# One block for setup and attention, with the row loads of two head pairs first

**Profile.** The page is one execution under the profiler, slowest core; times in us unless marked ns, Lnnn a source line. Parts: engine busy times, 40 slices in busy tenths (PEclk is TensorE's granted clock), DMA queues, the critical chain, the costliest instruction groups (busy, mean ns, idle before and its releaser), DMA issues.

```text
span 1044.2 us, 18844 instructions
## 1 busy us (share of the span) xinstructions
PE 965.2 (92%) x5357; PEld 818.0 (78%) x5358; DVE 619.0 (59%) x1644; ACT 391.5 (37%) x722; POOL 185.8 (18%) x259
## 2 busy tenths in 40 slices
PE   4999999999659999999999999639999999999994
PEld 3899999999547888888888888437888888888883
DVE  5766666666479888897896969694222225222231
ACT  3665565564162425333352433033222225222230
POOL 2273000000021111231221211012112112121110
PEclk9999999999669999999999999859999999999997
DMA  9898754720333333352452515014111115111110
GB/s 149 205 279 169 147 124 97 144 60 26 102 112 125 128 121 121 135 188 81 169 174 67 200 51 201 20 47 166 40 40 40 50 41 193 40 40 50 40 40 9
DMA packets 138521, 110.42 MB, mean 106 GB/s; under 512 B 101887, under 2 KB 114223, under 8 KB 138352
## 3 DMA queue, kind: packets, MB, share of 16 engines
q1 hardware_dynamic: 127440, 74.51, 27.0%
q0 software_dynamic: 11040, 35.42, 10.2%
HBM read 87.36 MB, written 23.33 MB: 106 GB/s over the span
## 4 chain that ended last, share of the span: by engine, by line
PE 88%; DVE 6%; issue 2%; DMA 1%; SPq 1%; DVEq 0%; ACT 0%; POOL 0%; POOLq 0%
PE PS L1135 29%; PE PS L1115 28%; PE PS L325 8%; PE PS L303 8%; PE PS L1123 4%; PE PS L313 4%; PE PS L1104 2%; PE PS L268 2%; PE PS L289 2%; PE PS L280 1%; DVE W L1243 1%; DMA k_rows<-in_k_dram 0%; SPq L56 0%; DMA xin<-attended,gather_rows 0%; DVE products L1254 0%
## 5 line engine op out<-in xcount | busy, mean ns | idle before, releaser
L1135 PE MATMUL PS<-W,hT_high 128*128 (+1 forms) x880 | 283.5, 404 | 3.9 <-DVE hT_low L1301 3.9
L1115 PE MATMUL PS<-W,xT_high 128*128 (+1 forms) x880 | 279.6, 399 | 6.2 <-DVE xT_low L1234 6.2
L1135 PEld LDWEIGHTS PS<-W,hT_high 128*128 128x128 f32 x880 | 162.9, 190 | 39.9 <-issue 4.3
L1115 PEld LDWEIGHTS PS<-W,xT_high 128*128 128x128 f32 x880 | 163.0, 190 | 38.8 <-DVE xT_low L1234 4.4
L1135 PE MATMUL PS<-W,hT_low 128*128 (+1 forms) x440 | 175.4, 399 | 0.0
L1115 PE MATMUL PS<-W,xT_low 128*128 (+1 forms) x440 | 173.6, 394 | 0.0
L1215 ACT ACTIVATE hT_high<-PS 128x512 fp32r<-128x512 f32 x110 | 59.8, 596 | 284.7 <-PE PS L1123 284.7
L1254 DVE CUSTOM_DVE_ANT_0 products<-y,gate_columns 128x512 f32<-128x512 f32 x236 | 148.8, 687 | 0.3 <-DVE logits_of_rows L1254 0.3
L1211 ACT ACTIVATE h<-PS 128x512 f32<-128x512 f32 x110 | 65.6, 597 | 176.3 <-PE PS L1115 176.3
L1262 DVE TENSOR_SCALAR y<-PS,gate 128x512 f32<-128x512 f32 x57 | 42.8, 751 | 146.4 <-PE PS L1135 142.9
L538 ACT ACTIVATE pbuf<-biased_scores,nmax 128x256 f32<-128x256 f32 (+1 forms) x192 | 87.3, 488 | 107.0 <-DVE nmax L425 105.5
(11 more groups left out here) (226 smaller groups left out, 1084.5 us busy)
## 6 DMA issues: line engine op xcount, KB each, us to landing
stage<-in_moe_w_dram SPq DMA_DIRECT2D x80, 512.0 KB, 4.7
mixed<-y POOLq DMA_DIRECT2D x30, 256.0 KB, 2.3
q_rows<-in_q_dram SPq DMA_DIRECT2D x32, 192.0 KB, 3.7
k_rows<-in_k_dram SPq DMA_DIRECT2D x32, 192.0 KB, 4.1
v_rows<-in_v_dram SPq DMA_DIRECT2D x32, 192.0 KB
attended<-x_rows SPq DMA_DIRECT2D x16, 384.0 KB, 3.3
v_before<-in_v_dram SPq DMA_DIRECT2D x32, 150.0 KB
stage<-in_moe_w_dram POOLq DMA_DIRECT2D x8, 512.0 KB, 9.3
```

The lines of the kernel that those rows point to most:

```text
L1115: last = pe.matmul(t.PS[:, f, :], lhs[:, c, :], t.W[:, bass.ds(w + part, 512)], start=c == 0 and n == 0, stop=c == KD - 1 and n == 2)
L1135: last = pe.matmul(t.PS[:, 2, :], lhs[:, c, :], t.W[:, bass.ds(off + (c * D + part), D)], start=c == 0 and n == 0, stop=c == KF - 1 and n ...
```

**Starting point.**

| what | value |
|---|---|
| time, median of 3 | 1046.15 us (1042.88 to 1047.5) |
| time of the profiled execution | 1046.11 us |
| its span | 1044.2 us |
| TensorE (PE) busy | 965.2 us, 92% |
| VectorE (DVE) busy | 619.0 us, 59% |
| ScalarE (ACT) busy | 391.5 us, 37% |
| GpSimd (POOL) busy | 185.8 us, 18% |
| q_rows, k_rows, v_rows: one transfer | 192 KB |
| v_before: one transfer | 150 KB |

**Task.**

```python
# attention: q, k, v are (4, 8, 768, 64) float32, n_global = 8, n_local = 96
rel = pos[:, None] - pos[None, :]
is_global = pos[None, :] < n_global
is_local = (rel >= 0) & (rel < n_local)
keep = is_global | is_local
dist = where(is_global & ~is_local, n_local, abs(rel))
scores = q @ k.T / sqrt(D) - slopes[h] * dist
scores = where(keep, scores, -1e9)
a = softmax(scores)                      # sum + 1e-9 below the line
x = (a @ v)  -> (3072, 512)

# twice, with E = 8, F = 1024; the second adds modality_bias[modality_id] to the logits
logits = x @ w_gate
e = argmax(logits); gate = softmax(logits)[e]
x = gate * (relu(x @ w1[e]) @ w2[e])
```

**Patch.** The setup block is dissolved; each engine's part of it now runs ahead of its part of attention, in the same block. SyncE begins with the q and k rows of pairs 0 and 1, then pair 0's v rows, then the rest of the batch. The small loads are issued by ScalarE. GpSimd makes the identity first, then the distance table (with a far value where a key lies behind the query), then the other constants. VectorE's chains are shorter. TensorE and ScalarE transpose and copy pair 0 before they read the flag, and TensorE waits for the constants, the small loads and the flag before its first score.

```diff
-def setup_block(nc, t, s, q, k, v, n_global, n_local, w_gate, w_gate2, mod_bias):
-    with nc.Block() as block:
-        @block.sync
-        def _(sp):
-            (par x2, wg x2, mbias are issued here)
-            load_pair(sp, t, s, "qk", q, k, v, 0, 0)
-            sp.wait_ge(s.small_loaded, 48)
...
+def setup(t, s, q, k, v, n_global, n_local, w_gate, w_gate2, mod_bias):
+    def sync(sp):
+        load_pair(sp, t, s, "qk", q, k, v, 0, 0)
+        load_pair(sp, t, s, "qk", q, k, v, 0, 1)
+        load_pair(sp, t, s, "v", q, k, v, 0, 0)
+        for p in range(2, H // 2):
+            load_pair(sp, t, s, "qk", q, k, v, 0, p)
+            load_pair(sp, t, s, "v", q, k, v, 0, p - 1)
+        load_pair(sp, t, s, "v", q, k, v, 0, H // 2 - 1)
+        for p in range(H // 2):
+            sp.wait_ge(s.qk_loaded[p], 64)
+            sp.wait_ge(s.v_loaded[p], VL)
+        sp.sem_inc(s.rows_loaded, 1)
+        sp.wait_ge(s.flag_ready, 1)
+    def gpsimd(pool):
+        pool.memset(t.ident[:, :], 0.0).then_inc(s.ident_made, 1)
+        pool.wait_ge(s.ident_made, 1)
+        pool.affine_select(out=t.ident[:, :], ...).then_inc(s.ident_made, 1)
+        pool.iota(t.iota_row[:, :], ...).then_inc(s.tables, 1)
+        for o in (0, PW):
+            pool.iota(t.rel[:, o:o + P], ...).then_inc(s.rel_made, 1)
+        pool.iota(t.rel[:, P:P + PREV], ...).then_inc(s.tables, 1)
+        pool.memset(t.rel[:, P + PREV:PW], FAR).then_inc(s.tables, 1)
+        pool.wait_ge(s.rel_made, 2)
+        for o in (0, PW):
+            pool.affine_select(out=t.rel[:, o:o + P], ..., fill=FAR, ...).then_inc(s.tables, 1)
+        ...
+    def scalar(act):
+        (par x2, wg x2, mbias are issued here)
+    def vector(dve):
+        dve.memset(t.qT[DH:P, 0, :, :], 0.0).then_inc(s.qT_cleared, 1)
+        dve.memset(t.qT[0:DH, 1, :, :], 0.0).then_inc(s.qT_cleared, 1)
+        dve.wait_ge(s.par_loaded, 32)
+        (7 instructions, the last of which sets the flag; 12 before)
+        dve.tensor_copy(t.banded[:, :], t.parf[:, 4:5]).then_inc(s.flag_ready, 1)
+        dve.wait_ge(s.tables, TABLES)
+        dist, lost = t.tmp[:, 0, :], t.tmp[:, 2, :]
+        dve.tensor_scalar(dist, t.rel, nl, None, ALU.min).then_inc(s.setup_chain, 1)
+        n[0] += 1
+        link(dve.tensor_scalar(lost, t.rel, nl, NEG / SCALE, ALU.is_ge, ALU.mult))
+        for o, w in ((0, P), (P + PREV, GK)):
+            link(dve.scalar_tensor_tensor(lost[:, o:o + w], t.iota_row[:, 0:w], ng, lost[:, o:o + w],
+                                          ALU.is_ge, ALU.mult))
+        dve.wait_ge(s.consts, CONSTS)
+        dve.wait_ge(s.flag_ready, 1)
...
 banded_attention, gpsimd:
+        pool.wait_ge(s.small_loaded, 48)
         pool.dma_start(t.modi[:, :, :], ...)
         pool.wait_ge(s.rows_loaded, 1)
+        pool.wait_ge(s.qT_cleared, 2)
...
 banded_attention, sync:
-            load_pair(sp, t, s, "v", q, k, v, 0, 0)
-            for p in range(1, H // 2):
-                for which in ("qk", "v"):
-                    load_pair(sp, t, s, which, q, k, v, 0, p)
...
 banded_attention, tensor:
+        pe.wait_ge(s.ident_made, 2)
+        transpose_qk(0, 0, True, range(4))
+        pe.wait_ge(s.consts, CONSTS)
+        pe.wait_ge(s.qT_cleared, 2)
+        pe.wait_ge(s.small_loaded, 48)
+        pe.wait_ge(s.flag_ready, 1)
         flag = pe.value_load(t.banded[0:1, 0:1], min_val=0, max_val=1)
...
 banded_attention, vector:
-            (16 linked instructions that build rel, loc and glo from GpSimd's tables)
             bias_tables(t, s, dve, [0])
...
 banded_attention, scalar:
+        act.sem_inc(s.qk_moved, 2)
+        move_qk(0, 0, range(4))
+        act.wait_ge(s.consts, CONSTS)
+        act.wait_ge(s.flag_ready, 1)
         flag = act.value_load(t.banded[0:1, 0:1], min_val=0, max_val=1)
```

**After the run.** Change in run time: -0.37%.

The changed kernel takes 1042.24 us (median of 15 runs, 1038.62 to 1047.18) where the kernel before takes 1046.57 (15 runs, 1042.85 to 1048.27). The ratio is 0.9963, with a 95% interval of 0.9949 to 0.9978: 3.9 us less, between 2.3 and 5.3. The profiled execution of the changed kernel took 1046.66 us, near the upper end of its range, against 1046.11 for the profiled execution before. It shows where a head start was lost, but it is one of the slowest, so not why the change gained 3.9 us.

What follows compares the result with a forecast made beforehand. TensorE was taken as bound by loads at the start, waiting 14.0 us for k_rows. Pair 1 landing 20.09 - 12.8 = 7.3 us earlier, less about 0.5, gave 6.8 us and 1039.3 us, range 1035.8 to 1044.0.

Steps and rivals of the forecast that it cites:

- the forecast 6.8: Pair 1's rows at the start: 7.3 us earlier, less about 0.5 us no longer hidden, carried to the end as 6.8 us.
- the sum: From pair 1's landing: 20.09 - 12.8 = 7.3 us earlier, less about 0.5, giving 6.8 us; none given back later.
- TensorE is bound by loads at the start, and what follows moves one for one with it.: Start: TensorE waits 14.0 us for k_rows in two waits; attention behind moves one for one with when it gets going.
- Rows issued at 0.9 us, pair 0 there at 6.5.: First row loads: issued from about 0.9 us instead of 3.42, pair 0 there some 2.5 us earlier, copies done by 11.
- Pair 1 at 12 to 13 us instead of 20.09, by the bytes of two pairs.: Pairs 0 and 1: 1.54 MB takes 8 us at 198 GB/s, about 10 at 150; pair 1 lands at 12 to 13.
- the 7.3: Pair 1's landing at the start: 20.09 - 12.8 = 7.3 us earlier, before the 0.5 us deduction.
- VectorE's table ends about 11, before it is needed.: VectorE's shorter table chain at the start should end about 11 us, before pair 1 lands at 12 to 13.
- 0.5 us lost as the first scores no longer hide in the wait.: Start of attention: first scores, biases and exponentials no longer hide in the wait for pair 1, costing about 0.5 us.
- The order of the loads and the merged block together.: Start: removing the barrier, small loads ahead of pair 0's rows, and its v rows ahead of pair 1 gives 6.8 us.
- The later stages depend on TensorE and on weights split by 100 us, so none of it should be given back.: After the start: later stages depend on TensorE and weights split by 100 us, so the whole 6.8 us should stay.
- The small loads could land so late that scoring starts at 22 us.: Rival at the start: small loads compete with bulk rows, scoring starts near 22 us, time 1048 us; slower had chance 0.03.

**Why the time fell by less than the head start.**

The prediction was 1039.3 us in a range of 1035.8 to 1044.0. The measured 1042.24 lies in the range, the direction is right, and the gain of 3.9 us is little more than half of the forecast 6.8. The likeliest case, faster by over 0.5%, had a chance of 0.70; the ratio of 0.9963 lies within 0.5%, which had 0.27. That the range held is in part luck: the sum had no term for what the changed kernel loses at the second batch, and only the width of the range took it in.

**The main cause.** The change puts TensorE 5 to 6 us ahead in the first batch, and most of that is given back at 54 to 65 us in both traces of the changed kernel, because the q and k rows of the second batch's first pair land too late. They share the DMA engines with 2 MB of clearing stores and the first weight loads that GpSimd starts at nearly the same time: k rows took 16.2 us to land, and 3.5 without that traffic. Before the change the last of them were in at 56.3 us and needed at 60.7; after it they were in at 57.1 and needed at 54.6. In the profiled execution the lead was 6.1 us at 43.8 us and 0.3 at 65.2; in a second trace 5.2 and 1.6. With GpSimd's traffic held until those rows were in, the lead stayed 6.0 at both places and the kernel took 1038.17 us, ratio 0.9919 (0.9897 to 0.9941), where the changed kernel beside it took 1043.53, ratio 0.9971 (0.9956 to 0.9985). The same hold in the kernel before gave nothing, 1.0006 (0.9996 to 1.0016). Holding the weight loads alone was enough: 1038.73 us, 0.9929 (0.9905 to 0.9954).

How the two queues shared the engines is in the packets only in part. From 44 to 48 us of the changed kernel, 254 packets of GpSimd's queue took 92.1% of the engines' time and 179 packets of the row loads' queue 5.0%: not far apart in number, and very far in time. Over the whole stretch of 37 to 58 us the numbers are far apart too: 1,253 packets of GpSimd's queue took 69.5%, and 5,245 of the row loads 31.6%. In which order the engines serve the queues is not shown.

**What stays open.** The lead at the second batch does not carry to the end one for one in a single execution. The profiled execution, 0.3 us ahead at 65 us, is 0.65 behind at the first matmul of the first routing (283.31 us, 282.66 before), 2.4 behind after the second routing (714.32, 711.93) and 0.8 behind at the end. Among eight traces, of all the kernels told of here, these three stages took 216.5 to 218.5, 427.9 to 431.2 and 329.1 to 332.3 us. The gains measured over many executions are also larger than the leads: 3.9 and 3.0 us where the two traces of the changed kernel keep 0.3 and 1.6, and 8.5 where the hold keeps 6.0; with the order of the loads alone it is the other way, 2.6 against 3.65. So the late rows are shown to cost what the hold gives back, about 5 us (1043.53 against 1038.17, and 4.4 to 5.7 us of lead at 65 us), and where the changed kernel gains the 1.4 to 3.6 us beyond its lead is not shown. Nor is the part of one more difference: in the changed kernel GpSimd's first store starts 1.0 us ahead of SyncE's q rows (36.44 and 37.43), where before the two start within 0.1.

Point by point:

- *TensorE is bound by loads at the start, and what follows moves one for one with it.* Right within the first batch. To the end of the kernel it holds roughly: with all of GpSimd's traffic held, the lead of 6 us came out as a gain of 8.5 us (6.2 to 10.8). At like granted clock the gain is about the lead: 5.2 us among the executions at 0.960 to 0.962, 6.4 among those at 0.965, of which the hold had three in six and the kernel before two in 25.
- *Rows issued at 0.9 us, pair 0 there at 6.5.* The issue was right (0.91), the landing wrong: the transposes began at 8.63 us, 0.4 earlier than before instead of 2.5. In three other traces of kernels with this start they began at 9.09 to 9.14, no earlier than before. It was taken for granted that rows land as fast behind an earlier issue. With pair 1's rows kept out of the queue they still began at 8.41, so it is not pair 1 that delays them; the rows came at 120 to 139 GB/s between 3 and 5 us, with the small loads beside them. The part of the small loads in it stays open.
- *Pair 1 at 12 to 13 us instead of 20.09, by the bytes of two pairs.* The rows were in at 12.1 us, so the landing is right, though not by its sum: 1.54 MB from 0.9 us at 150 to 198 GB/s (the page of the kernel before has 149 for its first slice of 26 us) ends at 9 to 11, and the rest had no source. TensorE got to pair 1 at 14.51 us because it followed pair 0's late scores at 13.06. 5.6 us came of the 7.3.
- *VectorE's table ends about 11, before it is needed.* Right: 10.47 us.
- *0.5 us lost as the first scores no longer hide in the wait.* Not seen: from 5.6 us at pair 1 the lead grew to 6.1 at the first logit group.
- *The order of the loads and the merged block together.* The order alone, in the kernel before, put TensorE 3.9 us ahead and took 1042.81 us, ratio 0.9975 (0.9961 to 0.9989). So the order is about two thirds of the lead, and merging the blocks with the shorter chains the other 1.0 to 2.1 us (the first routing-logit group comes at 43.80 to 44.93 us in four traces, and at 45.94 with the order alone). In time the order alone is worth as much as the whole change, which took 1043.53 us beside it.
- *The later stages depend on TensorE and on weights split by 100 us, so none of it should be given back.* This is the step that failed. It looked at when the weights would be ready and not at what their loads do to the rows of the next batch. That TensorE had no wait there before said nothing of how much slack there was, and it was 4.4 us: TensorE came to need the rows 6.1 us earlier, and they landed 0.8 us later. Of a lead of 6.1 and 5.2 us, 0.3 and 1.6 were left at 65 us.
- *The small loads could land so late that scoring starts at 22 us.* They were in by 8.5 us, 4.6 us before the first score.

**What to carry to other kernels.**

A head start at the front moves every consumer behind it, but not every load: here the need moved by 6.1 us, the issue by 1.1 to 2.25 and the landing not at all. Before a gain is carried to the end, take the first loads after the start that other traffic runs beside, and compare their landing with the time of need less the gain (56.3 us against 60.7 - 6.1 = 54.6 here); a wait that isn't in the trace yet is one place for the gain to go. Bulk traffic with much slack, as weights that TensorE first reads at about 300 us, can be released by the landing of the urgent rows instead of by the end of the rows before them; that was worth about 5 us here.

**What the runs showed of the hardware.**

- A wait of TensorE of 2.50 us (idle from 54.61 to 57.11 us) was followed by a granted clock of 0.50 from 58 to 64 us, and in a second trace a wait of 1.98 us (to 57.48) by 0.50 from 59 to 62 us. Besides the waits themselves, 3.3 us of the lead went behind the first and 1.6 behind the second; the 16 matmuls with v took 3.23 and 2.38 us, and 1.73 in the kernel before at a granted clock of 1.00. A wait of 4.96 us in the kernel before (to 20.09) was followed by 1.00 up to 30 us, so what brings the clock down is not shown.
- The same program gave times 9 us apart (1038.62 to 1047.18), more than the change is worth, and the times go with the mean granted clock: of the 15 executions the fastest had 0.965 and the two slowest 0.957. With GpSimd's traffic held, three executions at 0.965 took 1035.8 to 1036.3 us and three at 0.960 to 0.962 took 1040.1 to 1041.8. What decides the clock of an execution is not shown.
- 192 KB of k rows landed in 3.5 us beside other row loads, and in 10.9 and 16.2 us (medians of two) beside GpSimd's stores and loads, whose packets took 64.8 and 69.5% of the DMA engines' time.
